# Keys of the third pair loaded before the second pair's stacks, in the first period of an attention kernel

### What is the reference?

```python
q_rot, k_rot = (rotate(q), rotate(k))            # x1*cos - x2*sin, x1*sin + x2*cos
scores = scale * np.matmul(q_rot, k_rot.transpose(0, 1, 3, 2))
scores = scores - np.max(scores, axis=-1, keepdims=True)
attn = np.exp(scores)
attn = attn / (np.sum(attn, axis=-1, keepdims=True) + 1e-09)
attn_out = np.matmul(attn, v)                    # (4, 8, 576, 64)
x = attn_out.transpose(0, 2, 1, 3).reshape(B * S, H * D)
h = x @ w_in                                     # 512 x 2048
g = np.maximum(h, 0.0) + alpha * np.minimum(h, 0.0)
out = g @ w_out                                  # 2048 x 512
```

### What was edited?

In period 0 the load of the third pair's keys is issued right behind that of its queries, before the stacks of the second pair, as in all other periods. The values of pair 0 stay behind the stacks. The loads of values now count on two semaphores, one for even and one for odd pairs, and the product with the values waits on the one of its parity.

```diff
-        q_in, k_in, v_in = sem("q_in"), sem("k_in"), sem("v_in")
+        q_in, k_in = sem("q_in"), sem("k_in")
+        v_in = [sem("v_in0"), sem("v_in1")]
...
-                                 v_h[head + h, 0:QT * P, :].rearrange("(t p) d -> p t d", p=P)).then_inc(v_in, 16)
+                                 v_h[head + h, 0:QT * P, :].rearrange("(t p) d -> p t d", p=P)).then_inc(v_in[t % 2], 16)
...
                     if not is_opening(p):
                         load_v(b, t)
-                    if has_pair(p + 2) and not is_opening(p):
+                    if has_pair(p + 2):
                         load(p + 2, 1)
                     if has_pair(p + 1):
                         stack(p + 1, (t + 1) % 2, 0)
                         stack(p + 1, (t + 1) % 2, 1)
                     if is_opening(p):
                         load_v(b, t)
-                        load(p + 2, 1)
...
-            def pv(p, par, h):
+            def pv(b, t, h):
 
+                p, par = b * PAIRS + t, (t - 1) % 2
...
-                    pe.wait_ge(v_in, p * 64)
+                    pe.wait_ge(v_in[par], (b * (PAIRS // 2) + (t + 1) // 2) * 64)
```

More of the change, by code:

```diff
@@ L335, in load_v @@
                     sp.dma_start(raw[:, 0:QT, h * D:(h + 1) * D],
-                                 v_h[head + h, 0:QT * P, :].rearrange("(t p) d -> p t d", p=P)).then_inc(v_in, 16)
+                                 v_h[head + h, 0:QT * P, :].rearrange("(t p) d -> p t d", p=P)).then_inc(v_in[t % 2], 16)
                     sp.dma_start(raw[h * REM:(h + 1) * REM, QT, h * D:(h + 1) * D],
-                                 v_h[head + h, QT * P:S, :]).then_inc(v_in, 16)
+                                 v_h[head + h, QT * P:S, :]).then_inc(v_in[t % 2], 16)
             load(0, 0)
@@ L615, in period @@
                 p = b * PAIRS + t
-                par = (t - 1) % 2
                 turn(p, t, U_KQREM)
@@ L632, in period @@
                 score(p, t, A_TILES[3])
-                pv(p, par, 0)
+                pv(b, t, 0)
                 if not has_now(p):
@@ L647, in period @@
                 score(p, t, B_TILES[3])
-                pv(p, par, 1)
+                pv(b, t, 1)
                 if not has_now(p):
```

### Where does the old version spend its time?

One profiled execution on the slowest core, in us unless ns is written; L12 is line 12 of the kernel. 1 busy time (PEld: TensorE's weight loads), 2 busy tenths in 40 slices (PEclk: granted clock), 3 DMA queues, 4 the chain that ended last, 5 costly groups with the idle time before them and its releaser, 6 DMA issues.

```text
span 697.6 us, 12233 instructions
## 1 busy us (share of the span) xinstructions
PE 683.6 (98%) x4152; PEld 594.0 (85%) x4152; DVE 370.2 (53%) x682; ACT 316.9 (45%) x746; POOL 269.2 (39%) x258
## 2 busy tenths in 40 slices
PE   7889999999999999999999999999999999999998
PEld 7758888888888887698889999999999999999996
DVE  4758888888888887645643333234223422333322
ACT  2747777777777776533333222322222232223223
POOL 5565577667776512222222222222222222222222
PEclk9989999999999999999999999999999999999999
DMA  6896766655566644600001000100000000001001
GB/s 157 192 233 148 180 151 138 150 135 133 133 137 146 146 112 125 242 0 1 1 0 46 1 1 5 41 1 0 15 30 0 0 30 15 0 1 45 1 2 45
DMA packets 76879, 51.30 MB, mean 74 GB/s; under 512 B 61348, under 2 KB 61732, under 8 KB 76324
## 3 DMA queue, kind: packets, MB, share of 16 engines
q1 hardware_dynamic: 76402, 50.26, 28.7%
q10 hardware_dynamic: 434, 0.49, 0.3%
HBM read 22.95 MB, written 4.72 MB: 40 GB/s over the span
## 4 chain that ended last, share of the span: by engine, by line
PE 94%; SPq 2%; DMA 1%; DVE 1%; POOL 1%; ACT 0%; issue 0%
PE banks L667 29%; PE banks L696 28%; PE banks L587 13%; PE banks L545 11%; PE banks L609 10%; PE banks L605 2%; DMA k_two<-k_hi 1%; DMA raw_k<-in_k 0%; DMA cos_sb<-in_cos 0%; SPq L322 0%; DVE nmax L922 0%; SPq L304 0%; DVE pt L971 0%; SPq L321 0%; POOL swapped L412 0%
## 5 line engine op out<-in xcount | busy, mean ns | idle before, releaser
L482 POOL TENSOR_TENSOR g_lo<-g,g_hi 128x384 fp32r<-128x384 f32 (+1 forms) x98 | 99.8, 1018 | 309.6 <-ACT g_hi L867 306.4
L1037 DVE TENSOR_SCALAR g<-banks,alpha_sb 128x384 f32<-128x384 f32 (+1 forms) x98 | 59.8, 610 | 250.9 <-ACT pos L858 250.9
L667 PE MATMUL banks<-x_hi,w_in_lo 128*128 128x384 f32 x384 | 129.3, 337 | 0.0
L667 PE MATMUL banks<-x_hi,w_in_hi 128*128 128x384 f32 x384 | 129.2, 337 | 0.0
L667 PE MATMUL banks<-x_lo,w_in_hi 128*128 128x384 f32 x384 | 129.0, 336 | 0.0
L858 ACT ACTIVATE pos<-banks 128x384 f32<-128x384 f32 x96 | 47.1, 491 | 170.3 <-PE banks L667 170.3
L922 DVE TENSOR_REDUCE nmax<-banks 128x1 f32<-128x576 f32 x144 | 108.7, 755 | 27.4 <-PE banks L545 21.7
L696 PE MATMUL banks<-w_out_hi,g_hi 128*128 128x512 f32 x288 | 114.8, 399 | 0.3
L696 PE MATMUL banks<-w_out_hi,g_lo 128*128 128x512 f32 x288 | 112.9, 392 | 0.0
L696 PE MATMUL banks<-w_out_lo,g_hi 128*128 128x512 f32 x288 | 111.9, 389 | 0.0
L867 ACT ACTIVATE g_hi<-g 128x384 fp32r<-128x384 f32 (+1 forms) x98 | 50.9, 519 | 116.0 <-DVE g L1040 116.0
(11 more groups left out here) (86 smaller groups left out, 905.9 us busy)
## 6 DMA issues: line engine op xcount, KB each, us to landing
k_two<-k_hi SPq DMA_DIRECT2D x62, 160.0 KB, 2.9
out<-stage SPq DMA_DIRECT2D x18, 256.0 KB, 2.0
raw_q<-in_q SPq DMA_DIRECT2D x32, 128.0 KB, 2.7
raw_k<-in_k SPq DMA_DIRECT2D x32, 128.0 KB, 2.4
q_two<-q_hi SPq DMA_DIRECT2D x32, 128.0 KB, 2.3
q_two<-q_lo SPq DMA_DIRECT2D x32, 128.0 KB, 2.4
q_own<-q_hi SPq DMA_DIRECT2D x32, 128.0 KB, 2.4
raw_v<-in_v SPq DMA_DIRECT2D x32, 128.0 KB, 2.3
```

The lines of the kernel that those rows point to most:

```text
L482: nc.gpsimd.tensor_tensor(g_lo[f % 2][:, part], g[f % 2][:, part], g_hi[f % 2][:, part].bitcast(F32), ALU.subtract).then_inc(g_lo_done, 1)
L667: mm = nc.tensor.matmul(h_ps[f % 2], w[:, j, cols], xx[:, j, :], start=(step == 0), stop=(step == 3 * CT - 1))
L1037: nc.vector.tensor_scalar(g[f % 2][:, part], h_ps[f % 2][:, part], 0.0, alpha_sb[:, f:f + 1], ALU.min, ALU.mult).then_inc(neg_done, 1)
```

### How fast was the old version?

| | |
|---|---|
| median of 3 runs | 698.59 us (695.95 to 699.34) |
| the profiled execution | 699.36 us, span 697.6 us |
| TensorE (PE) | 683.6 us busy, 98% of the span |
| VectorE (DVE) | 370.2 us, 53% |
| ScalarE (ACT) | 316.9 us, 45% |
| GpSimd (POOL) | 269.2 us, 39% |
| DMA queue of SyncE (q1) | 50.26 MB, 28.7% of 16 engines |
| chain that ended last | PE 94%, SyncE's queue 2%, DMA 1%, DVE 1%, POOL 1% |

### Faster or slower?

New time over old: 0.9935, so faster.

The changed kernel takes 693.01 us (median of 6 runs, 692.75 to 693.98), the kernel before beside it 697.56 us (6 runs, 695.58 to 699.34). The ratio is 0.9935, with a 95% interval of 0.9919 to 0.9951. Over all rounds of this study together, the kernel before had 60 executions with a median of 697.9 us, and the changed one 17 with a median of 693.35 us (692.47 to 694.29).

What follows compares the result with a forecast made beforehand. TensorE was taken to bound the kernel nearly everywhere, leaving only its waits and clock to win. Wait 4.0 plus clock 2.7, less 0.9 given back, made 5.8 us, so 692.7 us was forecast, range 690.3 to 695.6 us.

Steps and rivals of the forecast that it cites:

- The wait goes, 4.0 us: Period 1, before the transposes of pair 2's rotated keys: TensorE's 3.96 us wait for GpSimd goes, keys done near 30.2 us.
- The low clock goes with it, 2.7 us: Behind that wait in period 1: work at clock 0.57 takes 6.59 us, at full clock 3.85 us; another 2.7 us won.
- The base: Time of the kernel before from which the forecast gain was taken: 698.59 us, a median of three executions.
- The keys' issues fit into the gap in SyncE's queue: Period 0: two key issues of 0.6 us nearly fit between 19.3 us and the first stack's issue at 20.61 us.
- About 1 us is given back at the stacks of pair 2: Pair 2's last stack lands after TensorE needs it at about 46.9 us: a wait of roughly 1 us, clock not lowered.
- The semaphores cost nothing: Loads of values: counting them on a second semaphore was to cost no time.
- The rival, 698.7 us by stacks that come 4 us late: SyncE's order delays pair 1's stacks; TensorE waits 4 us for pair 2's, clock falls: 698.7 us. Chances: within 0.5% 0.15, slower 0.03.

### Why was the prediction right?

The pairs are numbered from 0, so pair 2 is the third; its stacks are the copies of its queries and keys that a period's first stacked score tile waits for. The kernel before loaded the third pair's keys last in its first period, behind the second pair's stacks and the first pair's values; the change issues them 10.7 us earlier (19.39 instead of 30.06 us). The time went from 697.56 to 693.01 us. **The cause is that TensorE no longer waits 3.3 to 4.0 us for those keys, and that its clock, which fell in or right behind that wait in the traces and somewhere in 50 of 54 executions, now stays at full.** With the keys loaded early but rotated as late as before (ten repeats of a product on GpSimd), the kernel took 699.24 us: all of the gain hangs on when the rotated keys are ready.

- *The wait goes, 4.0 us.* Right in mechanism. GpSimd was to be done near 30.2 us and was done at 30.3 us. The size was that of one execution: a second trace in the old order has 3.32 us. There GpSimd had the keys and started on them at 33.25 us, and in the first at 34.02 us.
- *The low clock goes with it, 2.7 us.* Right in mechanism, too large for the usual execution. With 17 idle products on TensorE in the wait and the keys no earlier than before, the clock stayed at 1.00, the work behind took 3.89 us instead of 6.59 us, and the kernel took 696.38 us against 698.11 us. So idle time of TensorE lowered the clock, and that cost 1.7 us in the usual execution, not 2.7 us. By the Trainium skill, "TensorE: Matmul & The Clock Gate", section "HAM oscillation — how this bites in real kernels", a wait for a DMA between groups of matmuls, when it is long enough, makes the engine start the next group at half the clock. Here TensorE waited for GpSimd, which had waited for the DMA, and the traces agree in part: behind the wait of 3.96 us it started at half the clock (0.57 over the whole stretch), but behind one of 3.32 us it started at full clock (four transposes in 0.63 us) and the clock fell only 0.94 us later.
- *The base.* This is the step that put the forecast gain, 5.9 us, above the measured 4.6 us. The trace read was of an execution of 699.36 us with a mean clock of 0.995. Of 54 further executions of the kernel before with a known clock, 17 had 0.993 to 0.995 and a median of 699.1 us, 33 had 0.997 to 0.998 and 697.8 us, and 4 had no loss of clock and 696.3 us. The changed kernel has 0.999 or 1.000 in all 17 of its own, and 693.35 us. Between the profiled executions of the two kernels the gain was 6.2 us, close to the 5.8 us worked out; it was the median execution that had less to win. The loss of the middle group adds up: 4.5 us, of which about 1.6 us is the clock (5.50 us for the work that takes 3.86 us) and 2.9 us is the wait less what is given back. Since the changed kernel never falls into either slow group, its time also spreads less, 1.8 us against 4 us. That the forecast time, 692.7 us, came within 0.3 us of the measured 693.01 us is in part luck: the gain was worked out too large for the usual execution, and it was taken off a median of three executions, 698.59 us, that was itself 0.7 us above the 697.9 us of all 60. From 697.9 us the same gain would have given 692.1 us.
- *The keys' issues fit into the gap in SyncE's queue.* Right: the first stack went out at 20.64 us, before at 20.61 us.
- *About 1 us is given back at the stacks of pair 2.* Wrong in place, and about twice too large there: 0.51 us were lost at pair 2's stacks in the first pair of profiled executions, and two later traces of the changed kernel have no wait there. SyncE's queue was taken to be 1.1 us earlier at their last issue; it was 1.8 us earlier (44.08 us instead of 45.85 us). Pair 1's stacks are the ones that wait longer: 0.83 us on average over six traces with the keys loaded ahead of them (0.28 to 1.37 us), 0.36 us over five with the keys behind them (0.22 to 0.43 us). The time is lost at a single DMA issue of SyncE right after the keys', which took 1.73 us on average (1.07 to 2.30 us in eight traces) with the keys ahead and 1.16 us (0.90 to 1.29 us in five) without. Why that issue is slow was not settled: with the keys issued by ScalarE it still took 1.50 us in the one trace.
- *The semaphores cost nothing.* Right: alone they gave 0.9996 (0.9987 to 1.0005). By the Trainium skill, "DMA: Bandwidth & Descriptors", section "Why a DMA increments its semaphore by 16 and not by 1", two DMAs in flight need a semaphore each, as a count on a shared one can be filled by the later one. That is the reason for one semaphore to each of the two buffers of values; no run here has the new order with one counter, and none shows a count filled too early.
- *The rival, 698.7 us by stacks that come 4 us late.* It did not happen; the largest wait for stacks in any trace was 1.4 us.

What stays open: whether the rest of the waits for stacks, 0.3 to 1.1 us, can be had. Two copies or the two loads on ScalarE's queue gave 692.8 us, 0.9 us under the changed kernel itself in the same rounds, but the two copies on ScalarE together with the loads of `w_in` one period later gave 693.2 us. By the Trainium skill, "DMA: Bandwidth & Descriptors", section "Issuing engines are not separate DMA queues", a second issuing engine saves only the time of issuing; the runs neither show more than that nor rule it out.

### What carries over to other kernels?

A wait of TensorE can cost more than its length: look at the granted clock of the work behind it, and count that work at full clock as part of the gain. Before pricing a wait from one trace, ask whether that execution is the median one; here the three outcomes of the clock moved the base by 2.8 us, more than half of the gain. In a queue that issues in fixed order, a load on which a long chain hangs (DMA, GpSimd, TensorE) belongs ahead of copies for which there is slack, wherever the queue would wait anyway.

### What did the runs show of the hardware that had not been expected?

- A wait of TensorE of nearly one length had three outcomes. In the old order (waits of 3.3 and 4.0 us in the traces) the clock fell behind it for longer, for shorter, or in 4 of 54 executions not at all. In the two kernels whose traces have a wait of 1.17 us there, it stayed up in 8 of 10 executions (mean clock 0.999 or 1.000) and fell somewhere in 2 (0.998). It also fell somewhere in one of six executions of the kernel with two copies on ScalarE and `w_in` later (0.998), in whose one trace (of another execution) TensorE's longest wait from 18 us on is 1.30 us.
- The clock need not fall in the wait itself. Behind a wait of 3.32 us the first 0.94 us of work ran at full speed (0.63 us for four transposes), and the fall came after that; in a wait of 3.33 us (ten repeats on GpSimd) it came in the last part of the wait, and in one of 3.96 us earlier still, at 37.0 us of 38.1.
- Idle products on a blank block are enough to hold the clock: 17 products filled 3.96 us and won 1.7 us without making anything ready earlier. In one of five executions with 36 products the mean clock was still 0.997.
- A single DMA issue of SyncE, 0.6 us as a rule, took 0.9 to 2.3 us in each of 14 traces, at 20.7 to 21.5 us, and 0.6 us longer on average with two loads of keys issued just ahead of it (1.73 against 1.16 us, with ranges that overlap).
